# An attention and two expert layers on one core: denominators moved to GpSimd, reciprocals kept in PSUM, loads on two queues

## The diff under test

The first layer's denominator becomes one addition on GpSimd: ScalarE squares the hidden value already multiplied by the root of b[1], which is computed once by Ln, Exp and two Newton steps. The second Newton step of the reciprocal is written to PSUM in place of SBUF. The second layer's clamp writes a second buffer, and the numerator is made from the two. The odd windows of v and some of the loads of k and q are issued by ScalarE, the coefficients by SyncE. At the first output tile of the second layer the hidden tile goes first. All filler matmuls but 16 are gone, and PLACE and SLOT are new; of the first sixteen weight units GpSimd splits eight, before it was three.

```diff
-FILL = [4, 4, 6, 10, 13, 10, 16, 4, 24, 11, 4, 11]
-FILL_FIRST = 24
+FILL = []
+FILL_FIRST = 16
...
 PLACE (extracts)
-    ("pool", "rest_unit"): [None, 8, None, None, 12, None, None, None, 11, None, 13, ...
+    ("pool", "rest_unit"): [None, None, None, 10, 13, 101.333, None, 8, None, None, 100.5, 111.667, None, None, 103.333, 115.5, ...
-    ("sp", "load_windows"): [9, 11, 41, 45],
+    ("sp", "load_even"): [8, 9, 39, 41],
+    ("act", "load_odd"): [5, 3, 108.333, 117.25],
+    ("act", "load_k2"): [None, None, 2, 1],
+    ("act", "load_q2"): [None, 0],
...
 tensor
-                if m >= 0:
-                    (output_first, output_second)[tiles[m][0]](m)
-                if m + LAG < NT:
-                    hidden(m + LAG)
+                for work, q in (((hidden, m + LAG), (output, m)) if m == N1 else ((output, m), (hidden, m + LAG))):
...
 scalar
-                    act.activation(d, ps, ACT.Square, scale=1.0 / HS)
+                    act.activation(d, ps, ACT.Square, scale=b1_s)
-                        act.wait_ge(den_done, q - 1)
+                        act.wait_ge(pool_den, q - 1)
...
-                    act.wait_ge(nr_done, q - 1)
+                    act.wait_ge(g_done, q - 1)
...
 vector
-                    if layer == 0:
-                        dve.scalar_tensor_tensor(out=d, in0=d, scalar=b1_abs, in1=ab[q % 2][:, 0:w],
-                                                 op0=ALU.mult, op1=ALU.add).then_inc(den_done, 1)
-                    else:
-                        dve.tensor_scalar(d, d, EXP_20, None, ALU.min).then_inc(clamped, 1)
+                    dve.tensor_scalar(ab[q % 2][:, 0:w], d, EXP_20, 2.0, ALU.min, ALU.add).then_inc(clamped, 1)
...
-                        dve.scalar_tensor_tensor(out=d, in0=d, scalar=2.0, in1=d, op0=ALU.add,
+                        dve.scalar_tensor_tensor(out=d, in0=d, scalar=EXP_20, in1=ab[q % 2][:, 0:w], op0=ALU.min,
                                                  op1=ALU.mult).then_inc(den_done, 1)
...
-                    dve.scalar_tensor_tensor(out=d, in0=d, scalar=(2.0, 2.0 * K2)[layer], in1=r, op0=ALU.subtract,
+                    dve.scalar_tensor_tensor(out=r, in0=d, scalar=(2.0, 2.0 * K2)[layer], in1=r, op0=ALU.subtract,
                                              op1=ALU.mult).then_inc(nr_done, 1)
...
 gpsimd
+            def denominator(q):
+                w = width(q)
+                pool.wait_ge(h_read, q + 1)
+                d = den[q % 3][:, 0:w]
+                pool.tensor_tensor(d, d, ab[q % 2][:, 0:w], ALU.add).then_inc(pool_den, 1)
...
-            for q in range(NT):
-                schedule.until(100 + q)
-                rest(q)
+            for m in range(NT + 2):
+                if m < N1:
+                    schedule.until(done)
+                    denominator(m)
+                    done += 1
+                if m >= 2:
+                    schedule.until(done)
+                    rest(m - 2)
+                    done += 1
```

More of the change, by code:

```diff
@@ L29 @@
 PLACE = {
[L30 to L64, removed]
[13 rows of a table removed]
-    ("pool", "norm_down"): [3, 6, 100.333, 102.5, 106.5, 109.25, 114.5, 117.25],
-    ("pool", "norm_local"): [5, 7, 100.667, 101.6, 105.5, 109.5, 115.5, 117.5],
@@ L80 @@
[L80 to L83, removed]
[6 rows of a table removed]
-}
-SLOT = [1, 0, 5, 4, 6, 1, 11, 2, 10, 0, 5, 1, 5, 2, 0, 1, 2, 0, 1, 0, 9, 0, 2, 0, 1, 7, 8, 9, 2, 0, 1, 7]
-FILL = [4, 4, 6, 10, 13, 10, 16, 4, 24, 11, 4, 11]
@@ L96 @@
-FILL_FIRST = 24
+    ("act", "abs_coefficient"): [26],
+    ("act", "exp_down"): [18, 24, 102.6, 105.25, 126.333, 132.5, 144.5, 153.25],
+    ("act", "exp_local"): [17, 19, 45, 47, 123.667, 135.5, 145.667, 154.5],
+    ("act", "head_unit"): [25, 40, 30, 41, 42, 44, 50, 28, 49, 100.75, 100.5, 106.5, 102.4, 52, 102.8, 124.5,
+        163.333, 165.5, 163.667, 174.5, 189.5, 180.5, 171.5, 192.5, 198.5, 186.5, 168.5, 204.5, 172.5, 210.5,
+        216.5, 177.5],
+    ("act", "leave_head"): [129.8, 129.2, 153.75, 153.5, 183.5, 178.5, 201.333, 201.667, 225.667, 225.333],
@@ new lines @@
+    ("act", "load_k2"): [None, None, 2, 1],
+    ("act", "load_odd"): [5, 3, 108.333, 117.25],
+    ("act", "load_q2"): [None, 0],
+    ("act", "put_d"): [23, 22, 33, 32, 105.5, 105.75, 111.667, 111.333, 133.667, 133.333, 139.333, 139.667,
+        147.333, 147.667, 158.333, 157.333],
+    ("act", "put_down"): [27, 37, 106.25, 112.5, 134.5, 140.333, 149.667, 160.5],
+    ("act", "put_k"): [10, 6, 9, 8, 16, 15, 14, 13, 102.2, 117.75, 106.75, 104.5, 46, 48, 126.667, 123.333],
+    ("act", "put_p"): [21, 20, 36, 35, 100.25, 53, 114.333, 114.667, 129.6, 129.4, 137.333, 137.667, 149.333,
+        151.667, 157.667, 158.667],
@@ new lines @@
+    ("act", "put_q"): [7, 4, 12, 11, 29, 34, 39, 38, 118.5, 120.5, 51, 121.5, 140.667, 127.5, 145.333, 151.333],
+    ("act", "x_head"): [31, 43, 108.667, 117.5, 136.5, 142.5, 155.5, 162.5],
+    ("dve", "coefficients"): [29],
+    ("dve", "join"): [27, 28, 32, 34, 112.667, 112.833, 127.333, 127.667, 162.333, 162.667, 171.333, 171.667,
+        190.333, 190.667, 202.333, 202.667],
+    ("dve", "leave_rest"): [151.5, 149.5, 189.556, 189.889, 242.5, 232.5, 272.5, 271.5, 314.5, 315.5],
+    ("dve", "max_down"): [6, 5, 18, 21, 100.25, 102.333, 105.333, 105.667, 142.667, 141.5, 152.6, 152.2, 172.2,
+        172.6, 187.667, 187.333],
@@ new lines @@
+    ("dve", "max_local"): [8, 11, 33, 37, 137.6, 157.333, 174.6, 189.222],
+    ("dve", "pool_k"): [2, 1, 10, 4, 131.5, 112.5, 111.333, 147.333],
+    ("dve", "pool_q"): [0, 3, 31, 35, 137.4, 137.2, 169.5, 187.167],
+    ("dve", "rec_down"): [17, 25, 105.833, 112.167, 147.667, 154.667, 174.4, 189.444],
+    ("dve", "rec_local"): [15, 22, 40, 117.333, 142.333, 159.667, 175.667, 189.778],
+    ("dve", "rest_unit"): [26, 41, 30, None, None, None, 44, None, 43, 100.5, None, None, 117.667, 112.333, None,
+        None, 207.333, 211.5, 207.667, 226.5, 251.5, 236.5, 221.5, 256.5, 266.5, 246.5, 216.5, 276.5, 222.5, 286.5,
+        296.5, 230.5],
@@ new lines @@
+    ("dve", "sub_down"): [7, 12, 19, 23, 100.75, 102.667, 105.5, 107.5, 142.833, 142.5, 152.8, 152.4, 172.4, 172.8,
+        187.833, 187.5],
+    ("dve", "sub_local"): [9, 13, 36, 38, 137.8, 157.667, 174.8, 189.333],
+    ("dve", "sum_down"): [16, 24, 105.167, 111.667, 144.5, 154.333, 174.2, 189.111],
+    ("dve", "sum_local"): [14, 20, 39, 42, 142.167, 159.333, 175.333, 189.667],
[10 rows of a table added]
+    ("pool", "norm_down"): [3, 6, 101.667, 103.667, 117.667, 121.5, 129.333, 135.333],
+    ("pool", "norm_local"): [2, 7, 12, 105.667, 117.333, 123.333, 129.667, 135.667],
@@ new lines @@
+    ("pool", "pool_v"): [1, 0, 4, 5, 109.5, 105.333, 113.5, 107.667],
+    ("pool", "rest_unit"): [None, None, None, 10, 13, 101.333, None, 8, None, None, 100.5, 111.667, None, None,
+        103.333, 115.5, None, None, None, None, None, None, None, None, None, None, None, None, None, None, None,
+        None],
+    ("pool", "x_rest"): [9, 11, 107.333, 111.333, 123.667, 127.5, 136.5, 140.5],
[7 rows of a table added]
+    ("dve", "head_unit"): [None, None, None, None, None, None, None, None, None, None, None, None, None, None,
+        None, None, None, None, None, None, None, None, None, None, None, None, None, None, None, None, None, None],
+}
@@ L99, in attention_moe_moe @@
+SLOT = [4, 0, 5, 4, 6, 1, 5, 2, 11, 0, 4, 1, 6, 2, 0, 1, 2, 0, 1, 0, 9, 0, 2, 0, 0, 2, 8, 0, 1, 0, 0, 1]
+FILL = []
+FILL_FIRST = 16
 def attention_moe_moe(nc, q, k, v, w_in1, w_out1, a, b, w_in2, w_out2, out):
@@ L277, in attention_moe_moe @@
         mx_dwn, sm_dwn, rc_dwn = (small[0:NP, 27 + 4 * i:31 + 4 * i] for i in range(3))
-        coef = sb("coef", [128, 16], F32)
+        coef = sb("coef", [128, 20], F32)
         a_raw, b_raw = coef[:, 0:4], coef[:, 4:6]
         a_s = [coef[:, 6 + i:7 + i] for i in range(4)]
-        b0_s, b1_abs = coef[:, 10:11], coef[:, 11:12]
-        one_eps, two, ln_k = coef[:, 12:13], coef[:, 13:14], coef[:, 14:15]
+        b0_s, b1_abs, b1_s, b1_inv = (coef[:, 10 + i:11 + i] for i in range(4))
+        one_eps, two, ln_k = (coef[:, 14 + i:15 + i] for i in range(3))
         K2 = 2.0 ** -4
@@ L297, in attention_moe_moe @@
         coefs = sem("coefs")
+        b1_step = sem("b1_step")
         job_filled = sem("job_filled")
@@ L325, in attention_moe_moe @@
         den_done = sem("den_done")
+        pool_den = sem("pool_den")
         t2_done = sem("t2_done")
@@ L363, in wait_left, with wait_den @@
             eng.wait_ge(y_rest, max(turn["leave_rest", i] for i in pieces))
+        def wait_den(eng, q):
+            if q < N1:
+                eng.wait_ge(pool_den, q + 1)
+            else:
+                eng.wait_ge(den_done, q - N1 + 1)
         def wait_filled(eng, job):
@@ L422, in dma_k, with wait_k_slot @@
                               ).then_inc(k_loaded[i % K_SLOTS], 16)
+        def wait_k_slot(eng, i):
+            if i >= K_SLOTS:
+                for half in range(2):
```

(106 more changed lines are left out.)

## The computation

```python
# attention: pooled by 4 and repeated, plus a band of +-3 positions
x = out_up + out_local                      # to (1152, 512)
# first layer
h = x @ w_in1
P = a[0] + a[1]*h + a[2]*h*h + a[3]*h*h*h
Q = 1.0 + abs(b[0])*abs(h) + abs(b[1])*h*h
x = (P / (Q + 1e-06)) @ w_out1
# second layer
h = x @ w_in2
sp = where(h > 20, h, log1p(exp(min(h, 20))))
out = (h * tanh(sp)) @ w_out2
```

## Where the time went without the edit

| what | value |
|---|---|
| median of 3 runs | 490.9 us (488.08 to 491.73) |
| profiled execution | 487.18 us, span 485.4 us |
| TensorE matmul busy | 458.4 us (94%) |
| VectorE busy | 387.0 us (80%) |
| ScalarE busy | 302.2 us (62%) |
| GpSimd busy | 152.7 us (31%) |
| sync queue's transfers | 46692 packets, 29.31 MB |
| scalar queue's transfers | 2080 packets, 0.45 MB |

### Its profile

The page is one execution under the profiler, slowest core; times in us unless marked ns, Lnnn a source line. Parts: engine busy times, 40 slices in busy tenths (PEclk is TensorE's granted clock), DMA queues, the critical chain, the costliest instruction groups (busy, mean ns, idle before and its releaser), DMA issues.

```text
span 485.4 us, 11599 instructions
## 1 busy us (share of the span) xinstructions
PE 458.4 (94%) x4621; PEld 337.3 (69%) x4621; DVE 387.0 (80%) x671; ACT 302.2 (62%) x545; POOL 152.7 (31%) x155
## 2 busy tenths in 40 slices
PE   6879989899999999998999996999999999999995
PEld 4667777688888888898999973444445555557662
DVE  2636779988996898689999998487788888878883
ACT  2336977677776686789988865244445555555542
POOL 6444825463053133223222221121222222221221
PEclk8875999899999999999999999899999999999999
DMA  8999977951100000063221110000000200000101
GB/s 163 151 202 314 201 202 203 147 91 16 26 1 3 1 2 3 3 194 110 61 73 45 45 46 0 1 0 1 0 1 3 86 1 0 1 2 1 66 0 45
DMA packets 48826, 30.50 MB, mean 63 GB/s; under 512 B 34180, under 2 KB 42372, under 8 KB 48772
## 3 DMA queue, kind: packets, MB, share of 16 engines
q1 hardware_dynamic: 46692, 29.31, 27.8%
q10 hardware_dynamic: 2080, 0.45, 0.5%
HBM read 27.39 MB, written 2.36 MB: 61 GB/s over the span
## 4 chain that ended last, share of the span: by engine, by line
issue 41%; PE 33%; POOL 14%; SPq 8%; DMA 2%; DVE 1%; ACT 0%; POOLq 0%; DVEq 0%; ACTq 0%
PE bank L673 13%; POOL g_all L1150 12%; PE bank L652 11%; SPq L420 2%; PE bank L622 2%; SPq L428 2%; SPq L487 1%; DMA late<-in_q 1%; PE bank L696 1%; PE bank L509 1%; SPq L472 1%; DMA raw<-in_moe_w_out 1%; SPq L469 1%; PE bank L603 1%; PE bank L551 1%
## 5 line engine op out<-in xcount | busy, mean ns | idle before, releaser
L1150 POOL TENSOR_TENSOR g_all<-work,g_all 128x512 f16<-128x512 f32 (+1 forms) x80 | 88.9, 1111 | 274.5 <-ACT g_all L848 265.3
L696 PE MATMUL bank<-late,g_all 128*128 128x512 f16 x432 | 100.9, 383 | 5.4 <-DVE x_l L998 4.0
L673 PE MATMUL bank<-g_all,w 128*128 128x256 f16 (+1 forms) x960 | 102.5, 264 | 2.3 <-POOL g_all L1150 2.2
L652 PE MATMUL bank<-x_h,w 128*128 128x256 f16 (+1 forms) x640 | 101.0, 262 | 0.0
L652 PE MATMUL bank<-x_h,late 128*128 128x512 f16 (+2 forms) x384 | 97.0, 327 | 0.0
L673 PEld LDWEIGHTS bank<-g_all,w 128*128 128x128 f16 x960 | 87.4, 98 | 12.5 <-POOL g_all L1150 4.0
L836 ACT ACTIVATE bank<-work,coef 128x512 f32<-128x512 f32 (+1 forms) x80 | 52.2, 652 | 63.6 <-DVE work L1032 62.7
L652 PE MATMUL bank<-x_l,w 128*128 128x256 f16 (+1 forms) x320 | 83.8, 262 | 0.0
L696 PEld LDWEIGHTS bank<-late,g_all 128*128 128x128 f16 x432 | 42.3, 98 | 54.2 <-DVE x_l L998 4.4
L652 PEld LDWEIGHTS bank<-x_h,w 128*128 128x128 f16 x640 | 60.9, 98 | 4.7
L652 PE MATMUL bank<-x_l,late 128*128 128x512 f16 (+2 forms) x192 | 62.8, 327 | 0.0
(11 more groups left out here) (100 smaller groups left out, 632.3 us busy)
## 6 DMA issues: line engine op xcount, KB each, us to landing
raw<-in_moe_w_out SPq DMA_DIRECT2D x12, 512.0 KB, 4.5
raw<-in_moe_w_in SPq DMA_DIRECT2D x8, 512.0 KB, 5.1
late<-in_v SPq DMA_DIRECT2D x6, 432.0 KB
late<-in_v SPq DMA_DIRECT2D x8, 288.0 KB
out<-w SPq DMA_DIRECT2D x9, 256.0 KB, 2.3
late<-in_q SPq DMA_DIRECT2D x30, 72.0 KB, 3.4
late<-in_k SPq DMA_DIRECT2D x14, 144.0 KB, 6.9
x_h<-in_moe_w_in SPq DMA_DIRECT2D x3, 512.0 KB, 8.3
```

The lines of the kernel that those rows point to most:

```text
L652: last = pe.matmul(ps, w_in(l, wp)[:, kk, at], x[:, kk, t0:t0 + n], start=(kk == 0 and wp == 0 and x is x_h), stop=(kk == KD - 1 and wp == 1))
L673: last = pe.matmul(ps, w_out(0, wp)[:, f, 128 * d:128 * (d + 1)], g[q % 4][:, i * n:(i + 1) * n], start=(f == 0 and d % 2 == 0 and wp == 0 ...
L696: last = pe.matmul(y2_bank[row % 4][:, :], g[q % 4][:, i * n + 128 * t:i * n + 128 * (t + 1)], w_out(1, wp)[:, f, :], start=(f == 0 and wp ...
L1150: pool.tensor_tensor(g_l[q % 4][:, 0:w], num[q % 4][:, 0:w], g_h[q % 4][:, 0:w], ALU.subtract).then_inc(g_rest, 1)
```

## On the chip

The kernel now needs 2.4% less time.

The changed kernel takes 476.28 us (median of 4 runs, 476.01 to 479.86), the kernel before in the same comparison 489.49 us (488.05 to 491.73): a ratio of 0.9755, 95% interval 0.9713 to 0.9796. The profiled execution took 476.37 us, its span is 474.6 us, 10.8 us less than that of the profiled execution before.

A forecast was written before the change was run, and what follows sets the result against it. TensorE was taken as the limit from 100 us; before that it idles, with DMA engines full and VectorE nearly full from 75 to 100 us. Terms 4 + 4 + 3 = 11 us off 490.9 gave 480 us, range 468 to 494.

The forecast's parts named there:

- the layers' boundary: Where the second layer begins: one hidden tile running ahead hides most of the first output's 4.0 us wait, 3 us.
- Late first layer: From 100 us on TensorE is the limit, judged at 240 to 255 us; taking work from VectorE gives almost nothing.
- Start: Before 100 us TensorE has idle time, the clock falls and DMA engines are full; there the change can act.
- the crowded stretch up to 130 us: Up to 130 us: denominators and five more weight remainders moved off VectorE save 4 us.
- two queues: Odd window loads leave the sync queue, where one transfer holds the chain 4.85 us; weights come earlier, 4 us net.
- GpSimd had room: From 75 to 100 us GpSimd is busy 12.46 of 25 us, so it can take work from VectorE.
- counter-case: Without fillers TensorE's clock stays low through 60 us and denominators queue on GpSimd; 496 us; slower has chance 0.16.
- The other half of the counter-case: Denominators queue behind weight remainders on GpSimd; doubling the 20 us of attention work there costs more than is won.
- The second layer's numerator: In the second layer it saves VectorE time that nobody waits for: 0 us.

The follow-up runs named there:

- a second execution with the same start: The changed kernel with the output tile put back ahead of the hidden tile at the second layer's first tile: 476.17 us, ratio 0.9745.

## Review

### Why the sum was right and its terms were not

The forecast was 480 us, 11 us less; measured were 476.3 against 489.5, and 10.8 us between the two profiled executions. The sum held by luck: terms that were too large and too small made up for each other. Places in the kernel are told below by the hidden tiles, timed by ScalarE's first read of each; tiles 0 to 39 are the first layer's, 40 to 79 the second's.

- **Main cause: the layers' boundary, 5.8 of the 10.8 us.** The forecast gave it 3 us, for a hidden tile that now runs ahead while the second layer's first output waits 4.0 us. What suffices for nearly all of it is a line of the place table that the forecast did not read. VectorE's last remainder of the first layer's output stood behind six operations of the second layer and ended at 302.75 us; in the changed kernel only one stands before it. With that one number changed in the kernel before, and nothing else, it took 482.87 us in place of 488.4, and the boundary (tile 43 to 46) 16.03 us in place of 21.30. The order of the two tiles adds 0.5 us to that: with the output first again the boundary took 16.04 us against 15.54. Whether the order alone would have hidden part of the wait, as the forecast had it, was not run. The size was missed too: the wait of 4.0 us was followed by 3 us in which TensorE's granted clock was 0.50 and it did 8 matmuls; with the remainder moved, the clock stayed at 1.00 and it did 16 in these 3 us. So the wait cost more than its length.
- **Late first layer: "almost nothing" forecast, 3.3 us gained in tiles 24 to 36 (52.76 us before, 49.45 after).** The step that failed is that the forecast read one stretch, 240 to 255 us, in which TensorE's matmuls are busy for all 15 us, and took it for everything after 100 us. Where it looked, it was nearly right: tiles 29 to 36, which start at 239 to 267 us, took 28.12 us before and 27.69 after. The other 2.9 us were gained ahead of that stretch, in tiles 24 to 29 (24.64 against 21.76 us), where TensorE waited twice for the remainder that GpSimd makes, 1.27 and 0.64 us. Both times ScalarE split the heads of one or two weight units (L794) before it made the head of the tile (L848), from which GpSimd makes this remainder (L1150). The first wait in the kernel before, from three engines' timelines (start, duration, engine, line, what); VectorE had finished this tile at 216.63 us:

```profile
216.08 1.06 ACT L794 ACTIVATE late<-late 128x1024 f16<-128x1024 f32 x1
217.34 1.06 ACT L794 ACTIVATE late<-raw 128x1024 f16<-128x1024 f32 x1 [0.19 <-DMA raw<-in_moe_w_in]
218.30 0.62 ACT L848 ACTIVATE g_all<-work 128x512 f16<-128x512 f32 x1
219.00 1.68 POOL L1150 TENSOR_TENSOR g_all<-work,g_all 128x512 f16<-128x512 f32 x1 [4.38 <-ACT g_all L848]
220.73 2.79 PE L673 MATMUL bank<-g_all,w 128*128 128x256 f16 x24 [1.27 <-POOL g_all L1150]
```

  In the changed kernel the weight heads there stand behind the tile's head or apart from each other, and TensorE waits nowhere from 212 to 266 us. This is the boundary's mistake on another engine, but here it is read from the trace and not tested. What was run: moving the denominators back to VectorE left the twelve tiles at 49.44 us, and with all of the old arithmetic they took 50.14, though VectorE was full, so 2.6 of the 3.3 us come from the order of the work. Which part of the order is open: the second layer's weight units' places alone, put into the kernel before, made the tiles slower (54.47 us). How little busy matmuls say is seen from 240 to 255 us: they were busy 15.00 us in both kernels, the weight loads 14.71 us before and 15.00 after. The Trainium skill (Trainium Kernel Development and Optimization, Performance Expectations) says that matmul busy time is a bad metric, since matmuls are pipelined, and that the weight loads' busy share is a good one; the trace agrees.
- **Start: 8 us forecast (4 for the crowded stretch up to 130 us, 4 for two queues), not found.** The changed kernel was 3.2 us ahead at tile 12 and 1.7 us at tile 24; a second execution with the same start was level at tile 12 (136.74 us) and 1.5 us behind at tile 24. The step that failed is that GpSimd had room. Its operation was priced right (1.1 us forecast, 1178 ns measured), but the weight remainders that go to it as well had no price. There are four of them, not five: of the first sixteen weight units GpSimd splits four in the kernel before, not three as the text ahead of the diff has it, and eight after. One costs it 1.02 + 2.13 us where VectorE takes 1.22. From 75 to 100 us GpSimd was busy 22.88 of 25 us. The chain of the changed kernel in this stretch (start us, us, what) runs on GpSimd, but for one load of v:

```profile
73.44 1.16 POOL g_all L1211
74.60 1.02 POOL raw L1192
...
75.70 2.13 POOL w L1194
77.83 1.77 POOL late L1177
...
79.89 1.27 POOL work L1201
81.16 1.12 POOL g_all L1211
82.28 0.70 POOL late L1163
...
85.53 5.78 DMA late<-in_v
```

  The weight remainder (L1192, L1194), pieces of attention (L1177, L1163) and the denominator (L1201) stand in line with the remainder that the output needs (L1211). Tiles 0 to 8 did get shorter (49.9 us in place of 60.5), but tile 0 came 7.9 us later and tiles 12 to 20 took 3.6 us more.
- **Two queues: 4 us forecast, from a transfer that did not move.** The 4.85 us that the forecast took for an odd window are the issue of an 8.8 KB piece of the first even window. The changed kernel still issues it from SyncE, where it took 6.08 us. What did leave SyncE counts all the same: issues on its queue made up 27.5 of the first 50 us of the chain before, and 2.0 us in the changed kernel. With the odd windows and the loads of k and q on one queue again they made up 24.4 us and the changed kernel took 480.62 us, 4.3 more; the intervals of the two ratios overlap, so about 4 us are likely and not shown. If they are right, the forecast's number is so by luck. The Trainium skill (Trainium Kernel Development and Optimization, Key Constraints) says that transfers issued from several engines run on the same 16 DMA engines, and that issuing from several only saves issue time. The trace fits: the issues left the chain, and in the first 25 us the DMA engines were full either way (share 1.03 before, 1.12 after). From 75 to 100 us, at 0.86 before, they were not, though the forecast counted that stretch as full too.
- **The fillers: no term in the sum, and the largest single item of the start.** The forecast had them in its counter-case only: without them a low clock at the start was to cost more than is won. In the kernel before, leaving them out put the clock at 0.50 from 9 to 50 us, and it took 487.44 us, a ratio of 1.0012 (0.9977 to 1.0048). Put back into the changed kernel, they cost 8.5 us (484.83 us, ratio 0.9914 against 0.9755, with intervals apart), and 8.9 us of its chain from 50 to 95 us are fillers. The other half of the counter-case, denominators that queue behind weight remainders on GpSimd, is what the start shows.
- **The second layer's numerator: 0 forecast, 0 found.** From tile 46 to 79 both kernels take 150.6 us.

The change's title names arithmetic; most of the gain was in its table of places. With the old arithmetic and the new order the kernel took 479.47 us, so the three named operations are worth about 3 us of 13 at most, and the intervals (0.9777 to 0.9868, and 0.9713 to 0.9796) overlap.

### What to carry to other kernels

When one engine waits for the last of several results, look at what stands ahead of that result in its own engine's order: moving one operation forward gave 5.5 us here (482.87 against 488.4), while forty operations put back on that engine cost 3.3 us, within the scatter of the runs. Judge TensorE's room by weight loads and by time per tile, not by busy matmuls, and in every stretch: one that is full says nothing of the one ahead of it. Before a row of the chain is taken as the price of a transfer, look which transfer it is. Where work moves to another engine, add up everything that moves there, each at the price of the new engine.

### What was not expected of the hardware

- VectorE's numerator of the second layer, both operands in SBUF, 128x512, took 0.68 and 0.69 us where no GpSimd arithmetic ran beside it (at 285.3 and 294.6 us in the kernel before) and 1.32 us where GpSimd's subtraction ran for 59% of it. Reading the two operands from two buffers changed nothing (1.32 us again). Products with one operand in PSUM stayed at 0.68.
- A clock at half for 41 us of the start, with the fillers left out, cost no time in the kernel before, and one wait of 4.0 us in full swing cost 5.3, half clock after it included.
